# Second MLP of a mix-and-two-MLPs kernel: full-row matmuls exchanged for half-row ones, with two column blocks at a time

## The chip, the cores and the metric

One core of one Trainium2 chip runs the whole kernel. The metric is the device time of one execution in microseconds: the median of several runs, lower is better.

## The reference

There are 8192 tokens of 192 numbers. Step one mixes each token with the six before it, by softmax weights per head (8 heads, 7 taps). Step two is a gated MLP with 1536 hidden columns. Step three, the one that the change is about, is the second MLP:

```python
h = x @ w_in            # (8192, 192) @ (192, 2048)
g = h * np.cos(h)
return (g @ w_out)      # (8192, 2048) @ (2048, 192)
```

All is in float32. The kernel multiplies in the matrix engine's reduced float32 form and keeps accuracy by splitting a number in a rounded part (hi) and what the rounding left (lo); a product then takes three matmuls (hi x hi, hi x lo, lo x hi).

## The kernel before

The tokens are cut in 16 tiles of 512 (four groups of 128). All engines run their own instruction stream, with semaphores written by hand; the order of work on each engine is the order of the code. The first MLP runs over all 16 tiles, storing its result, transposed and split, in device memory; then the second MLP runs over the 16 tiles.

**First MLP.** The dimension of 192 doesn't fill 128 rows twice, so the first MLP works in half-row matmuls: one on rows 0 to 63 (top), one on rows 64 to 127 (bottom), issued in turn and accumulating into different banks. Per column block `up1` issues nine such pairs of 512 columns (line 811, in `up_half`), with gates in the top and values in the bottom, and `down1` five pairs (line 815). For this, `xS` holds the same numbers as `xT` with the two halves exchanged (two swap transfers per tile on SP, line 231, `swap_halves`).

**Second MLP.** Each tile has 16 column blocks of 128. For each block, in this order of engines:

- TensorE, `up2` (line 913) through `project_up` (line 794): five matmuls on all 128 rows, 512 columns each, into one bank of `up` (a ring of four banks).
- ScalarE, `turns_of` (line 456): h/2pi + 1/4 as a whole number; VectorE, `frac_of` (line 680): what is left; ScalarE, `cos_of` (line 461): the sine of it; VectorE, `prod_of` (line 687): times h; ScalarE, `hi_of` (line 467): the rounded part `gh`; GpSimd (line 350): the rest `gl`. All are on 128 x 512.
- TensorE, `down2` (line 841): for each group of 128 tokens, the group's `gl` and `gh` are the loaded weights, and the rows of w_out stream past: 192 columns (hi only, lines 856 and 858) and 384 columns (hi and lo beside each other, lines 855 and 859), into one bank of `acc` per token group.

`segment2` sets TensorE's order: up of block f + 5, then down of block f. At the end of a tile ScalarE copies the lo half of each bank (`output2_lo`, line 412), VectorE adds the halves (`output2_sum`, line 620), and SP stores the tile (`turn2`, line 291). SP loads the first MLP's result of the tile after next in one transfer (`load_y1`, line 239).

The weights of the second MLP are loaded in `load_w2` (lines 224 and 226, 12 transfers with rows of 512 numbers) once the first MLP's weights are split; SP goes on to a load of x (line 212) and the next swap behind it. They are split on ScalarE and GpSimd in the last two tiles of the first MLP. At the change from the first to the second MLP, `up2` of the first blocks stands between the last `down1`.

```python
hi = (acc[:, j, 0:2 * D], gh[:, r, tok], w)            # 384 columns
lo = (acc[:, j, 0:D], gl[:, r, tok], w[:, 0:D])        # 192 columns
```

Of the kernel before, what the change touches and what calls it, by code (L numbers as in the profile page):

```python
# [8 lines left out]
ALU = mybir.AluOpType  # L9
AX = mybir.AxisListType  # L10

P = 128
# [11 lines left out]
STEPS1 = TILES * F1  # L24
DB = D - P
HT = TJ * HEADS
EARLY = 3 * HT
LAG1, LAG2 = 3, 5
# [22 lines left out]
def mix_and_mlps(nc, x, w_gen, w_gate, w_val, w_out1, w_in, w_out2, out):  # L51
    with ExitStack() as ctx:
# [3 lines left out]
        def sem(name):  # L56
# [27 lines left out]
        w2h = sb("w2h", [P, F2 // CH, 2, CW], F32R)  # L84
        w2l = sb("w2l", [P, F2 // CH, 2, CW], F32R)
# [5 lines left out]
        hid = sb("hid", [P, RING, N], F32)  # L91
        turns = tapw[:, :, :].bitcast(I32).rearrange("p a k -> p (a k)")[:, 0:2 * N] \
            .rearrange("p (s n) -> p s n", s=2)
        gh = sb("gh", [P, RING, N], F32R)
# [8 lines left out]
        ylo = tap_a  # L103
# [42 lines left out]
        def w2_raw(c, q):  # L146
            o = (2 * c + q) * CW
            return raw[:, o:o + CW]
# [5 lines left out]
        w2_in = [sem(f"w2_in{c}") for c in range(F2 // CH)]  # L154
# [33 lines left out]
        acc_block = sem("acc_block")  # L188
        down_done = sem("down_done")
        ylo_done = sem("ylo_done")  # L190
# [7 lines left out]
        def _(sp):  # L198
# [65 lines left out]
            for c in range(F2 // CH):  # L264
                load_w2(c)
# [19 lines left out]
            def turn2(t, parity, fetch=True):  # L285

                if fetch:
                    sp.wait_ge(h_up, (t + 1) * F2)
                    load_y1(t + 2, parity)
                sp.wait_ge(acc_free, t * 4 + 4 * TILES + 8)  # L290
                sp.dma_start(out_v[t], ysum).then_inc(y_stored, 16)
# [10 lines left out]
        def _(pool):  # L302
# [37 lines left out]
            for c in range(F2 // CH):  # L340
                for q in range(2):
                    pool.wait_ge(w2_hi, 2 * c + q + 1)
                    nc.gpsimd.tensor_tensor(w2l[:, c, q, :], w2_raw(c, q), w2h[:, c, q, :],  # L343
                                            ALU.subtract).then_inc(w2_lo, 1)
            for c in range(F2 // CH):
                split_wo2_lo(c)
            with pool.Fori(0, TILES * F2 // RING) as i:
                for r in range(RING):
                    pool.wait_ge(hi2, i * RING + (r + 1))
                    nc.gpsimd.tensor_tensor(gl[:, r, :], hid[:, r, :], gh[:, r, :],  # L350
                                            ALU.subtract).then_inc(lo2, 1)
# [3 lines left out]
        def _(act):  # L355
# [10 lines left out]
            def split_w2_hi(c, q):  # L366
                act.wait_ge(w2_in[c], 3 * 16)
                nc.scalar.activation(w2h[:, c, q, :], w2_raw(c, q), ACT.Copy).then_inc(w2_hi, 1)  # L368
# [36 lines left out]
            def output2_lo(t):  # L405

                for j in range(TJ):
                    if j < TJ - 1:
                        act.wait_ge(acc_block, t * (TJ - 1) + (j + 1))
                    else:  # L410
                        act.wait_ge(down_done, (t + 1) * F2 + STEPS1)
                    nc.scalar.activation(ylo[:, j, :], acc[:, j, D:2 * D], ACT.Copy,
                                         scale=TWO_PI).then_inc(ylo_done, 1)
# [32 lines left out]
            def segment1_last(t, u, extra={}):  # L446
                for f in range(LAG1, F1):
                    step1(t, u, f, last=True, extra=extra.get(f))
                for j in range(LAG1):
                    step2_start(j)  # L450
                output1_copy(t)

            def turns_of(t, f):
                j = t * F2 + f
                act.wait_ge(h_up, j + 1)
                nc.scalar.activation(turns[:, f % 2, :], up[:, f % 4, :], ACT.Copy,  # L456
                                     bias=QUARTER).then_inc(turns_done, 1)

            def cos_of(j, f):
                act.wait_ge(frac_done, j + 1)  # L460
                nc.scalar.activation(hid[:, f % RING, :], hid[:, f % RING, :], ACT.Sin,  # L461
                                     scale=TWO_PI_BELOW).then_inc(cos_done, 1)

            def hi_of(j, f):
                act.wait_ge(prod2_done, j + 1)
                act.wait_ge(down_done, j + (STEPS1 - RING + 1))
                nc.scalar.activation(gh[:, f % RING, :], hid[:, f % RING, :], ACT.Copy).then_inc(hi2, 1)  # L467

            def step2(t, f):
                j = t * F2 + f  # L470
                turns_of(t, f)
                cos_of(j - 1, (f - 1) % F2)
                hi_of(j - 2, (f - 2) % F2)

            def step2_start(j):
                turns_of(0, j)
                if j >= 1:
                    cos_of(j - 1, j - 1)
                if j == 2:
                    hi_of(0, 0)  # L480
                    hi_of(1, 1)

            def segment2(t, last=False):
                for n in range(F2):
                    f = n + LAG2
                    if f < F2:
                        step2(t, f)
                    elif not last:
                        step2(t + 1, f - F2)
                if last:  # L490
                    j = TILES * F2
                    cos_of(j - 1, F2 - 1)
                    hi_of(j - 2, F2 - 2)
                    hi_of(j - 1, F2 - 1)
                output2_lo(t)
# [31 lines left out]
            segment1(TILES - 2, 0, extra={10: lambda: split_w2_hi(0, 0), 11: lambda: split_w2_hi(0, 1)},  # L527
                     then={0: lambda: split_w2_hi(1, 0), 1: lambda: split_w2_hi(1, 1)})
            segment1_last(TILES - 1, 1, extra={3: lambda: split_w2_hi(2, 0), 4: lambda: split_w2_hi(2, 1),
                                               6: lambda: split_w2_hi(3, 0), 7: lambda: split_w2_hi(3, 1),  # L530
                                               8: lambda: split_wo2(0), 9: lambda: split_wo2(1),
                                               10: lambda: split_wo2(2), 11: lambda: split_wo2(3)})
            step2_start(3)
            output1_hi_a(TILES - 1)
            step2(0, 4)
# [7 lines left out]
        def _(dve):  # L543
# [71 lines left out]
            def output2_sum(t):  # L615

                dve.wait_ge(y_stored, t * 16 + 16 * (TILES + 1))
                for j in range(TJ):
                    dve.wait_ge(ylo_done, t * TJ + (j + 1))
                    nc.vector.scalar_tensor_tensor(ysum[:, j, :], acc[:, j, 0:D], TWO_PI, ylo[:, j, :],  # L620
                                                   op0=ALU.mult, op1=ALU.add).then_inc(acc_free, 1)

# [45 lines left out]
            def segment1_last(t, u):  # L668
                for f in range(LAG1, F1):
                    step1(t, u, f, one_ahead=False, two_ahead=False)  # L670
                for j in range(LAG1):
                    step2_start(j)
                output1_sum(t)

            def frac_of(t, f):

                j = t * F2 + f
                r = f % RING
                dve.wait_ge(turns_done, j + 1)
                nc.vector.scalar_tensor_tensor(hid[:, r, :], up[:, f % 4, :], QUARTER,  # L680
                                               turns[:, f % 2, :], op0=ALU.add,
                                               op1=ALU.subtract).then_inc(frac_done, 1)

            def prod_of(j, f):
                r = f % RING
                dve.wait_ge(cos_done, j + 1)
                nc.vector.tensor_tensor(hid[:, r, :], hid[:, r, :], up[:, f % 4, :],  # L687
                                        ALU.mult).then_inc(prod2_done, 1)

            def step2(t, f):  # L690
                j = t * F2 + f
                dve.wait_ge(lo2, j - (RING - 1))
                frac_of(t, f)
                prod_of(j - 1, (f - 1) % F2)

            def step2_start(j):
                frac_of(0, j)
                if j >= 1:
                    prod_of(j - 1, j - 1)

            def segment2(t, last=False):
                for n in range(F2):
                    f = n + LAG2
                    if f < F2:
                        step2(t, f)
                    elif not last:
                        step2(t + 1, f - F2)
                if last:
                    prod_of(TILES * F2 - 1, F2 - 1)
                output2_sum(t)  # L710
# [66 lines left out]
            step2_start(3)  # L777
            output1_lo_a(TILES - 1)
            step2(0, 4)
# [7 lines left out]
        def _(pe):  # L787
            def project_up(dst, parity, wh, wl, q, f):

                c, cols = f // CH, slice(f % CH * P, (f % CH + 1) * P)  # L790
                passes = ((wh[:, c, q, cols], 0), (wl[:, c, q, cols], 0), (wh[:, c, q, cols], 1),
                          (wh[:, c, q + 1, cols], 2), (wl[:, c, q + 1, cols], 2))
                for n, (w, part) in enumerate(passes):
                    ins = nc.tensor.matmul(dst, w, xT[:, parity, part, :], start=n == 0,  # L794
                                           stop=n == len(passes) - 1)
                return ins

# [191 lines left out]
```

## Time and profile before

| what | value |
|---|---|
| median of 3 runs | 1256.52 us (1255.97 to 1258.06) |
| the profiled execution's own time | 1258.62 us |
| span in the profile | 1256.3 us, granted TensorE clock 0.995 on average |
| TensorE busy | 1221.3 us (97%), 9000 matmuls and 9000 weight loads |
| VectorE, ScalarE, GpSimd busy | 894.5, 749.8, 371.7 us |
| transfers | 69.18 MB, 55 GB/s on average |

How to read it: times are in microseconds from the first instruction; PE is TensorE's matmul, PEld its weight load, DVE VectorE, ACT ScalarE, POOL GpSimd, SP the engine whose queue issues the transfers. L with a number is a line of the kernel. Matmuls are pipelined, so that the records of consecutive ones overlap; starts tell more than lengths.

### The profile page before, as it was taken

Reading aid. Unit: us, or ns where it says so; the run is one execution under the profiler, and the core shown is the slowest. Engines: PE = TensorE matmul, PEld = TensorE weight load, DVE = VectorE, ACT = ScalarE, POOL = GpSimd, SP = SyncE. Lnnn points to the kernel's source line nnn. Section 1 sums busy time; section 2 is a strip of 40 time slices with the busy share of each in tenths; the row PEclk is TensorE's granted clock in tenths of the full one; section 3 lists DMA queues with packets and bytes.
Section 4 is the critical chain, followed back from the end, with each engine's and each line's share of the span. In section 5 each row is a group of like instructions: output and inputs, shape, how many; then the busy total and the mean of one; then the engine's idle time right before and its main releaser. Section 6 shows DMA issues by size and latency. Waiting matters only on the chain.

```text
span 1256.3 us, 24800 instructions
## 1 busy us (share of the span) xinstructions
PE 1221.3 (97%) x9000; PEld 1054.7 (84%) x9000; DVE 894.5 (71%) x1385; ACT 749.8 (60%) x1398; POOL 371.7 (30%) x295
## 2 busy tenths in 40 slices
PE   3889999999999999999999999999999999999998
PEld 2678888888888888888887999999999999999998
DVE  5897888888888888888767565566556555655664
ACT  2454444445444445444567777777777777777776
POOL 4200000000000000000134555555555555555555
PEclk9999999999999999999999999999999999999999
DMA  7515211222111222111401110110101001011100
GB/s 158 146 44 149 82 45 49 69 81 81 56 50 56 81 81 69 38 56 51 127 26 51 38 38 25 38 38 13 38 38 38 25 38 38 13 38 38 38 4 22
DMA packets 18491, 69.18 MB, mean 55 GB/s; under 512 B 1956, under 2 KB 5666, under 8 KB 18336
## 3 DMA queue, kind: packets, MB, share of 16 engines
q1 hardware_dynamic: 18464, 68.81, 17.9%
q8 instruction: 18, 0.29, 0.1%
q14 instruction: 9, 0.07, 0.0%
HBM read 37.34 MB, written 18.87 MB: 45 GB/s over the span
## 4 chain that ended last, share of the span: by engine, by line
PE 92%; DVE 4%; DMA 2%; issue 1%; ACT 1%; SPq 0%; DVEq 0%
PE up L811 29%; PE up L794 23%; PE acc L815 16%; PE acc L859 15%; PE acc L858 7%; DMA xS<-xT 1%; PE acc L855 1%; DVE gl L654 1%; DMA xs<-in_x_dram 1%; DVE hid L638 1%; PE up L867 1%; PE acc L856 0%; PE acc L940 0%; DVE tapw L731 0%; DVE tap_b L550 0%
## 5 line engine op out<-in xcount | busy, mean ns | idle before, releaser
L350 POOL TENSOR_TENSOR gl<-hid,gh 128x512 fp32r<-128x512 f32 x256 | 329.4, 1287 | 257.2 <-ACT gh L467 257.2
L680 DVE SCALAR_TENSOR_TENSOR hid<-up,tapw 128x512 f32<-128x512 f32 x256 | 177.0, 692 | 232.4 <-ACT tapw L456 226.2
L794 PE MATMUL up<-xT,w2h 128*128 128x512 f32 x768 | 259.9, 392 | 0.8 <-DVE hid L687 0.8
L456 ACT ACTIVATE tapw<-up 128x512 int32<-128x512 f32 x256 | 154.2, 603 | 153.5 <-PE up L794 153.4
L811 PE MATMUL up<-xS,w1h 64*128 64x512 f32 x1152 | 237.1, 388 | 2.6 <-DVE mixed L554 2.6
L423 ACT ACTIVATE hid<-up 128x512 f32<-128x512 f32 x192 | 114.9, 599 | 172.7 <-PE up L811 172.6
L436 ACT ACTIVATE gh<-hid 128x512 fp32r<-128x512 f32 x192 | 121.5, 633 | 148.7 <-DVE hid L638 148.6
L794 PE MATMUL up<-xT,w2l 128*128 128x512 f32 x512 | 200.7, 392 | 0.0
L811 PE MATMUL up<-xT,w1h 64*128 64x512 f32 x1152 | 196.2, 391 | 3.7 <-DVE hid L638 2.6
L815 PE MATMUL acc<-gh,wo 64*128 64x512 f32 x1152 | 196.5, 391 | 2.2 <-DVE y_a L597 2.2
L638 DVE TENSOR_TENSOR hid<-hid,up 128x512 f32<-128x512 f32 x192 | 131.3, 684 | 78.0 <-ACT hid L423 76.8
L343 POOL TENSOR_TENSOR w2l<-raw,w2h 128x512 fp32r<-128x512 f32 x8 | 10.4, 1298 | 569.2 <-ACT w2h L368 569.2
L687 DVE TENSOR_TENSOR hid<-hid,up 128x512 f32<-128x512 f32 x256 | 173.5, 678 | 0.3 <-ACT hid L461 0.2
L794 PEld LDWEIGHTS up<-xT,w2h 128*128 128x128 f32 x768 | 145.0, 189 | 25.3 <-issue 1.4
L811 PEld LDWEIGHTS up<-xS,w1h 64*128 64x128 f32 x1152 | 143.9, 185 | 25.2 <-DVE mixed L554 3.0
L461 ACT ACTIVATE hid<-hid 128x512 f32<-128x512 f32 x256 | 160.9, 629 | 0.3 <-DVE hid L680 0.2
L467 ACT ACTIVATE gh<-hid 128x512 fp32r<-128x512 f32 x256 | 160.7, 628 | 0.6 <-DVE hid L687 0.5
L654 DVE TENSOR_TENSOR gl<-hid,gh 128x512 fp32r<-128x512 f32 x192 | 141.6, 737 | 21.1 <-ACT gh L436 21.1
L811 PE MATMUL up<-xT,w1l 64*128 64x512 f32 x576 | 150.7, 390 | 5.9 <-DMA xS<-xT 5.9
L859 PE MATMUL acc<-w1l,gh 128*128 128x384 f32 x512 | 155.1, 360 | 0.0
L815 PE MATMUL acc<-gl,wo 64*128 64x512 f32 x768 | 151.1, 389 | 0.0
L811 PE MATMUL up<-xS,w1l 64*128 64x512 f32 x576 | 149.8, 388 | 0.0
(83 smaller groups left out, 1840.9 us busy)
## 6 DMA issues: line engine op xcount, KB each, us to landing
xs<-in_x_dram SPq DMA_DIRECT2D x14, 960.0 KB
xS<-xT SPq DMA_DIRECT2D x32, 384.0 KB, 4.9
first_mlp_out<-outs SPq DMA_DIRECT2D x16, 768.0 KB, 3.3
xT<-first_mlp_out SPq DMA_DIRECT2D x16, 768.0 KB, 4.3
out_dram<-outs SPq DMA_DIRECT2D x16, 384.0 KB, 2.3
xs<-in_moe_w_out_dram SPq DMA_DIRECT2D x1, 1536.0 KB, 8.9
tapw<-in_weight_gen_dram SPq DMA_DIRECT2D x1, 1456.0 KB, 11.0
raw<-in_moe_w_gate_dram SPq DMA_DIRECT2D x3, 384.0 KB, 11.1
```

The costliest lines, as they stand in the source:

```text
L350: nc.gpsimd.tensor_tensor(gl[:, r, :], hid[:, r, :], gh[:, r, :], ALU.subtract).then_inc(lo2, 1)
L456: nc.scalar.activation(turns[:, f % 2, :], up[:, f % 4, :], ACT.Copy, bias=QUARTER).then_inc(turns_done, 1)
L461: nc.scalar.activation(hid[:, f % RING, :], hid[:, f % RING, :], ACT.Sin, scale=TWO_PI_BELOW).then_inc(cos_done, 1)
L467: nc.scalar.activation(gh[:, f % RING, :], hid[:, f % RING, :], ACT.Copy).then_inc(hi2, 1)
L638: nc.vector.tensor_tensor(hid[:, r, :], hid[:, r, :], up[:, b, :], ALU.mult).then_inc(prod_done, 1)
L654: nc.vector.tensor_tensor(gl[:, r, :], hid[:, r, :], gh[:, r, :], ALU.subtract).then_inc(lo1, 1)
L680: nc.vector.scalar_tensor_tensor(hid[:, r, :], up[:, f % 4, :], QUARTER, turns[:, f % 2, :], op0=ALU.add, op1=ALU.subtract).then_inc(frac_ ...
L687: nc.vector.tensor_tensor(hid[:, r, :], hid[:, r, :], up[:, f % 4, :], ALU.mult).then_inc(prod2_done, 1)
L794: ins = nc.tensor.matmul(dst, w, xT[:, parity, part, :], start=n == 0, stop=n == len(passes) - 1)
L811: return nc.tensor.matmul(up[:, bank, :], w[rows, c, k, cols], x_part[rows, u, part, :], start=n == 0, stop=n == len(passes) - 1)
L815: return nc.tensor.matmul(acc[:, bank, :], lhs[rows, :], g[rows, :], start=start, stop=stop)
L859: ins = nc.tensor.matmul(*hi, start=False, stop=f == F2 - 1)
```

## The change

The second MLP takes the form of the first. Two column blocks (a step) are computed at once, one by the top rows and one by the bottom rows, in nine pairs of half-row matmuls of 512 columns, into two banks. The elementwise operations work on both banks in one instruction of 1024 columns each; GpSimd's stays at 512. `frac_of` and `cos_of` no longer use `hid` but a buffer of two steps (`fracs`). The down multiplies each token group in three passes of 192 columns (gh with the hi part, gh with the lo part, gl with the hi part), each a top and a bottom half-row matmul that add into two half sums in different banks; the halves are added at the end of the tile, two token groups per instruction. TensorE runs two steps ahead in place of five blocks. `load_w2` has 16 transfers with rows of 128 numbers, and `load_y1` loads `xS` too, in three transfers.

```diff
+TWOS = F2 // 2
-LAG1, LAG2 = 3, 5
+LAG1 = 3
+AHEAD = 2
...
-            def load_w2(c):
-                cols = slice(c * CW, (c + 1) * CW)
-                sp.dma_start(w2_raw(c, 0), w_in[0:P, cols]).then_inc(w2_in[c], 16)
-                for a in (0, DB):
-                    sp.dma_start(w2_raw(c, 1)[a:a + DB, :], w_in[P:D, cols]).then_inc(w2_in[c], 16)
+            def load_w2():
+                for n in range(2):
+                    for r in range(TWOS):
+                        cols = slice((2 * r + n) * P, (2 * r + n + 1) * P)
+                        sp.dma_start(w2_raw[n * DB:(n + 1) * DB, r, :, :],
+                                     w_in.rearrange("(k p) n -> p k n", k=KS)[:, :, cols]).then_inc(w2_in, 16)
...
             def load_y1(t, parity):
-                sp.dma_start(xT[:, parity, :, :].bitcast(F32).rearrange("p q n -> p (q n)"),
-                             y1_dram[t]).then_inc(y1_in[parity], 16)
+                y1 = y1_dram[t].rearrange("p (q n) -> p q n", q=3)
+                sp.dma_start(xT[:, parity, :, :].bitcast(F32), y1).then_inc(y1_in[parity], 16)
+                for to, of in ((slice(0, DB), slice(DB, P)), (slice(DB, P), slice(0, DB))):
+                    sp.dma_start(xS[to, parity, :, :].bitcast(F32), y1[of, :, :]).then_inc(y1_in[parity], 16)
...
+            def turns_of(j, r):
+
                 act.wait_ge(h_up, j + 1)
+                nc.scalar.activation(turns, two(up, r), ACT.Copy, bias=QUARTER).then_inc(turns_done, 1)
+
+            def hi_of(j, r):
+
+                act.wait_ge(prod2_done, j + 1)
+                act.wait_ge(down_done, j * 2 + (STEPS1 - 2))
+                nc.scalar.activation(two(gh, r), two(hid, r), ACT.Copy).then_inc(hi2, 1)
...
+            def step2(t, r, between=None):
+                j = t * TWOS + r
+                turns_of(j, r)
+                hi_of(j - 1, r - 1)
+                if between:
+                    between()
+                cos_of(j, r)
...
+            def prod_of(j, r):
+
+                if not (isinstance(j, int) and j < 2):
+                    dve.wait_ge(lo2, j * 2 - 2)
                 dve.wait_ge(cos_done, j + 1)
+                nc.vector.tensor_tensor(two(hid, r), fracs[:, r % 2, :, :], two(up, r), ALU.mult).then_inc(prod2_done, 1)
...
+            def down2_half(rows, f, j, g, w, start=False, stop=False):
+                dst = out_acc[j // 2 + (0 if rows is top else 2)][:, j % 2, :]
+                return nc.tensor.matmul(dst, g[rows, f % RING, j * P:(j + 1) * P], w[rows, :], start=start, stop=stop)
+
             def down2(t, f):
 
-                pe.wait_ge(lo2, t * F2 + (f + 1))
+                if f % 2 == 0:
+                    pe.wait_ge(hi2, t * TWOS + (f // 2 + 1))
                 if f % CH == 0:
                     pe.wait_ge(wo2_lo, f // CH + 1)
...
                 for j in range(TJ):
...
+                    if f == 0 and j % 2 == 0:
+                        pe.wait_ge(acc_free, t * 2 + (4 * TILES + 3 + j // 2))
+                    start = f == 0 and j % 2 == 0
+                    down2_half(top, f, j, gh, wh, start=start)
+                    down2_half(bottom, f, j, gh, wh, start=start)
+                    down2_half(top, f, j, gh, wl)
+                    down2_half(bottom, f, j, gh, wl)
+                pe.wait_ge(lo2, t * F2 + (f + 1))
+                for j in range(TJ):
+                    stop = f == F2 - 1 and j % 2 == 1
+                    down2_half(top, f, j, gl, wh, stop=stop)
+                    ins = down2_half(bottom, f, j, gl, wh, stop=stop)
+                    if f == F2 - 1 and j == 1:
+                        ins.then_inc(acc_half, 1)
                 ins.then_inc(down_done, 1)
...
+            def up2(t, u, r):
+                j = t * TWOS + r
+                if r == 0:
+                    pe.wait_ge(y1_in[u], (t - u) * 24 + 48)
...
+                    pe.wait_ge(prod2_done, j - 1)
+                pe.wait_ge(w2_lo, r + 1)
+                w = (w2h[:, r, :, :], w2l[:, r, :, :])
+                b = r % 2 * 2
+                for n in range(PASSES):
+                    up_half(top, b, u, w, slice(0, P), n)
+                    ins = up_half(bottom, b + 1, u, w, slice(0, P), n)
+                ins.then_inc(h_up, 1)
 
             def segment2(t, u, last=False):
 
-                for n in range(F2):
-                    f = n + LAG2
-                    if f < F2:
-                        up2(t, u, f)
+                for r in range(TWOS):
+                    if r + AHEAD < TWOS:
+                        up2(t, u, r + AHEAD)
                     elif not last:
-                        up2(t + 1, 1 - u, f - F2)
-                    if n == 1:
-                        down2(t, 0)
-                    if n >= 1:
-                        down2(t, n)
+                        up2(t + 1, 1 - u, r + AHEAD - TWOS)
+                    down2(t, 2 * r)
+                    down2(t, 2 * r + 1)
```

At the end of a tile, ScalarE copies the bottom half sums in two operations and VectorE adds the top ones in two; both stand between `frac_of` and `prod_of` (VectorE) or `hi_of` and `cos_of` (ScalarE) of the next tile's second step. At the change of MLP the last output of the first MLP stands there in the same way.

## Rows read from the trace of the kernel before

**Rows 1.** The page: busy time per engine, chain by engine, and code fetches

```profile
PE 1221.3 (97%) x9000; PEld 1054.7 (84%) x9000; DVE 894.5 (71%) x1385; ACT 749.8 (60%) x1398; POOL 371.7 (30%) x295
...
q8 instruction: 18, 0.29, 0.1%
...
PE 92%; DVE 4%; DMA 2%; issue 1%; ACT 1%; SPq 0%; DVEq 0%
```

**Rows 2.** Chain in order of time: start, us, what; change of MLP, second MLP

```profile
661.06 1.36 PE up L794 x5
662.42 1.35 PE acc L815 x10
...
709.38 2.28 PE up L794 x10
745.98 2.28 PE up L794 x10
```

**Rows 3.** One tile of the second MLP: busy time and count by engine, clock, transfers

```profile
709.38:745.98 36.60, 36.60 (x210) 33.24 (x209) 21.70 (x37) 26.85 (x54) 20.59 (x16) 1.00 0.10 33
```

**Rows 4.** Timeline of a second-MLP block's down: start, length, engine, line, operation

```profile
900.20 0.25 PE L858 MATMUL acc<-w1h,gl 128*128 128x192 f32 x1
900.20 0.19 PEld L859 LDWEIGHTS acc<-w1h,gh 128*128 128x128 f32 x1
900.29 0.36 PE L859 MATMUL acc<-w1h,gh 128*128 128x384 f32 x1
900.31 0.19 PEld L858 LDWEIGHTS acc<-w1h,gl 128*128 128x128 f32 x1
...
900.49 0.25 PE L858 MATMUL acc<-w1h,gl 128*128 128x192 f32 x1
```

**Rows 5.** Chain in order of time, first MLP: one up, one down

```profile
657.89 2.04 PE up L811 x18
659.93 1.13 PE acc L815 x10
```

**Rows 6.** Timeline, first MLP, weight loads of half-row pairs with nothing ahead

```profile
572.78 0.30 PEld L815 LDWEIGHTS acc<-gh,wo 64*128 64x128 f32 x4
...
573.94 0.19 PEld L811 LDWEIGHTS up<-xT,w1h 64*128 64x128 f32 x2 [0.17 <-DVE hid L638]
574.05 0.19 PEld L811 LDWEIGHTS up<-xT,w1l 64*128 64x128 f32 x2
```

**Rows 7.** Groups by line and shape: count, busy us, mean ns, idle before, releasers

```profile
L680 DVE SCALAR_TENSOR_TENSOR hid<-up,tapw 128x512 f32<-128x512 f32 x256 | 177.0, 692 | 232.4 <-ACT tapw L456 226.2 <-POOL gl L350 6.0
L620 DVE SCALAR_TENSOR_TENSOR outs<-acc,tap_a 128x192 f32<-128x192 f32 x64 | 18.4, 351 | 3.7 <-ACT tap_a L412 3.7
...
L456 ACT ACTIVATE tapw<-up 128x512 int32<-128x512 f32 x256 | 154.2, 603 | 153.5 <-PE up L794 153.4
L412 ACT ACTIVATE tap_a<-acc 128x192 f32<-128x192 f32 x64 | 15.9, 336 | 2.6 <-PE acc L859 2.6
```

**Rows 8.** Timeline of SP: first and last of the 12 loads of the weights

```profile
100.39 0.37 SPq L224 DMA_DIRECT2D raw<-in_moe_w_in_dram  x1
...
107.67 0.60 SPq L226 DMA_DIRECT2D raw<-in_moe_w_in_dram  x1
```

**Rows 9.** Transfers by issue: count, size of one, median us to landing

```profile
raw<-in_moe_w_gate_dram SPq DMA_DIRECT2D x3, 384.0 KB, 11.1
raw<-in_moe_w_val_dram SPq DMA_DIRECT2D x3, 384.0 KB, 12.6
raw<-in_moe_w_out_dram SPq DMA_DIRECT2D x3, 384.0 KB, 13.5
```

**Rows 10.** Timeline: a wait for a swap; two places at the change of MLP

```profile
120.46 0.50 PE L811 MATMUL up<-xT,w1l 64*128 64x512 f32 x1 [1.60 <-DMA xS<-xT]
...
663.37 1.92 DVE L654 TENSOR_TENSOR gl<-hid,gh 128x512 fp32r<-128x512 f32 x1 [2.08 <-ACT gh L436]
...
673.57 0.50 PE L794 MATMUL up<-xT,w2h 128*128 128x512 f32 x1 [0.76 <-DVE hid L687]
```

**Rows 11.** One line's instructions, lengths min/median/max: warm-up matmuls on one identity

```profile
L940 PEld LDWEIGHTS acc<-ident x40: 186/264/333, 16.3 to 23.5; 128*128 128x128 f32 x40
```

More of the change, by code:

```diff
@@ L483, in segment2, with two @@
-            def segment2(t, last=False):
-                for n in range(F2):
-                    f = n + LAG2
-                    if f < F2:
[L487 to L495, printed above, removed]
+            def two(ring, r):
+                return ring[:, r % 2 * 2:r % 2 * 2 + 2, :]
@@ new lines, in step2 @@
+            def step2(t, r, between=None):
[5 more added lines that the diff above has]
+                cos_of(j, r)
+            def segment2(t, last=False):
+                for r in range(AHEAD, TWOS):
+                    step2(t, r)
+                if not last:
+                    step2(t + 1, 0)
+                    step2(t + 1, 1, between=lambda: output2_copy(t))
+                else:
+                    hi_of(t * TWOS + TWOS - 1, TWOS - 1)
+                    output2_copy(t)
@@ L670, in segment1_last, with two, frac_of @@
                     step1(t, u, f, one_ahead=False, two_ahead=False)
[L671 to L678, printed above, removed]
+            def two(ring, r):
+                return ring[:, r % 2 * 2:r % 2 * 2 + 2, :]
+            def frac_of(j, r):
                 dve.wait_ge(turns_done, j + 1)
-                nc.vector.scalar_tensor_tensor(hid[:, r, :], up[:, f % 4, :], QUARTER,
-                                               turns[:, f % 2, :], op0=ALU.add,
+                nc.vector.scalar_tensor_tensor(fracs[:, r % 2, :, :], two(up, r), QUARTER, turns, op0=ALU.add,
@@ new lines, in step2 @@
+            def step2(t, r, between=None):
+                j = t * TWOS + r
+                frac_of(j, r)
+                if between:
+                    between()
+                prod_of(j, r)
+            def segment2(t, last=False):
+                for r in range(AHEAD, TWOS):
+                    step2(t, r)
+                if not last:
+                    step2(t + 1, 0)
+                    step2(t + 1, 1, between=lambda: output2_sum(t))
+                else:
+                    output2_sum(t)
@@ L787, in _ @@
         def _(pe):
[L788 to L796, printed above, removed]
@@ L814, in down_half, with up_half @@
+            PASSES, XT_PASSES = len(top_passes), 4
+            def up_half(rows, bank, u, w, cols, n):
+                x_part, part, low, k = (top_passes if rows is top else bottom_passes)[n]
+                return nc.tensor.matmul(up[:, bank, :], w[low][rows, k, cols], x_part[rows, u, part, :],
+                                        start=n == 0, stop=n == PASSES - 1)
             def down_half(rows, bank, lhs, g, start, stop):
@@ L888, in up1 @@
                 b = 2 * pair_of(u, f)
[L889 removed]
+                w, cols = (w1h[:, f // CH, :, :], w1l[:, f // CH, :, :]), slice(f % CH * P, (f % CH + 1) * P)
+                for n in range(PASSES):
                     if f == 0 and n == XT_PASSES:
                         pe.wait_ge(swap_in[u], (t - u) * 16 + 32)
[L892 removed]
+                    if f == TPOS and not last and n == PASSES - 1:
                         pe.wait_ge(prod_done, k)
                         pe.wait_ge(att, (t + 2) * ATT_OPS)
[L895 to L896 removed]
+                    gate = up_half(top, b, u, w, cols, n)
+                    val = up_half(bottom, b + 1, u, w, cols, n)
                 gate.then_inc(gate_up, 1)
```

186 lines of the change are left out of this document (55 added, 131 removed).

## The prediction

> **What bounds the kernel now.** I read the page's busy shares first: TensorE is busy 97% of the span, the next engine 71% [rows 1]. Busy time of overlapping matmuls says little of pace, so next came the chain of waits: 92% of it is TensorE [rows 1], and in the second MLP it repeats one pattern 15 times at steps of 36.60 us [rows 2]; such a stretch measured by itself shows TensorE without a gap, the clock at 1.00 and no other engine above 26.85 us [rows 3]. So the second MLP runs at TensorE's pace: 16 tiles, each 8 pairs of column blocks, 36.60 / 8 = 4.575 us per pair of blocks. The question is only what TensorE needs for a pair of blocks afterwards, so I went into one block by the timeline.
>
> There the reader should look at the weight loads (PEld), not only at the matmuls [rows 4]. A 192-column matmul starts at 900.20, and the load for the 384-column one behind it starts with it. That 384-column matmul is shown from 900.29, yet the load that follows it, which in this stream starts with the matmul ahead of it, comes only at 900.31, and the next matmul at 900.49. So the short matmul held its place 0.11 us, not the 192 / 2.4 = 80 ns that its columns need, and the 384-column one 0.18 us. All four short ones of the block do this (load to load 0.11 us in each). I read it as: a 128-column load takes 0.11 us, one load can be ahead, and no matmul can follow another faster. A 512-column matmul hides its load: five in 1.14 us, 0.228 each [rows 2].
>
> For half-row pairs the same can be seen in the first MLP. Normally a pair of 512 columns takes 2.04 / 9 = 0.2267 us, the two loads hidden [rows 5]. Where the engine had nothing to hide them behind (after a wait, and after the transposes), the second pair of loads starts 0.11 us after the first: 573.94 to 574.05; and four loads span 0.30 us, which is 0.11 plus one load's 0.19 [rows 6]. So two half-row loads run beside each other, but each pair of them still takes 0.11 us.
>
> **The change, part by part.**
> *Up.* Nine half-row pairs for two blocks replace ten full passes: 9 x 0.2267 = 2.04 us against 2 x 1.14 = 2.28. Gain 0.24 us per pair of blocks.
> *Down.* Per token group, one 384- and one 192-column matmul (0.29 us from 900.20 to 900.49 [rows 4]; per block 4.575 / 2 - 1.14 = 1.1475) become three half-row pairs of 192 columns with six loads. By columns nothing changes, 3 x 192 = 384 + 192. By loads it does: before, one long matmul hid one of two loads, now every pass is a short one. Twelve pairs x 0.11 = 1.32 us per block, 2.64 per pair of blocks against 2 x 1.1475 = 2.295. Loss 0.345. The bounds of a pass: below, its columns with the overhead of a 512-column pair, 0.080 + (0.2267 - 0.2133) = 0.0933 us; above, the two loads one after the other, 0.22. I take 0.11, because the half-row pairs of rows 6 are this very operand form; read to 0.01 us in several places it lies within about 0.107 to 0.113. Break-even is (4.575 - 2.04) / 24 = 0.1056 us.
> *A pair of blocks*: 2.04 + 2.64 = 4.68, that is +0.105; x 128 = **+13.4 us**.
> A rule speaks the other way. The Trainium skill, page "TensorE: Matmul & The Clock Gate", section "Back-to-back issue gap", gives columns / 2.4 + 2.5 ns, 82.5 ns for a pass of 192; by it, as an estimate, the down would take 24 x 0.0825 = 1.98 us and the change would save 71 us. The rows show 0.11 for the short matmul and 0.2267 rather than 0.216 for 512 columns, so the sum goes by the rows; the first rival is that case, worked out from rows.
>
> *Elementwise on 1024 columns.* ScalarE's 0.603 at 512 and 0.336 at 192 columns give by their slope about 1.03 at 1024 (I take 1.05 for all three); VectorE's 0.692 and 0.351 give 1.24 [rows 7]. GpSimd's 16 operations in 20.59 us, 1.287 each [rows 3], stay. Busy per pair of blocks: ScalarE 3.15, VectorE 2.48, GpSimd 2.57, all below 4.68. The chain turns, frac, cos, prod is 4.6 us plus four hand-offs, taken at 0.1 as an estimate: 5.0. TensorE needs its result (the banks of two steps before) only after two down parts and one up part, 2.64 + 2.04 + 2.64 = 7.3 us. Cost nothing; cover 2.3 us; without it a step is late by the excess. The round-off parts come at about 6.0 + 1.3 and + 2.6; the down of that step starts at 9.4 and its third passes wait 0.9 more: covered by 3.
> *Tile change.* The two copies and two sums stand between frac and prod of the next tile's second step and make prod some 1.2 us late, inside the same cover; the banks come free (0.5 + 0.55 us after the first half is done) during the up part of 2.04 us that follows. Nothing, as before.
> *SP.* load_y1 issues three transfers for one, some 0.9 us in place of 0.33, a whole tile ahead of their use; the store behind them waits for the sums anyway. Nothing. GpSimd's and ScalarE's weight splits shrink (384 for 512 columns), off the path.
> *Loading the second MLP's weights.* 12 issues become 16, and rows of 2 KB become 512 B. The issues took 100.39 to 108.27 us, late ones 0.60 each [rows 8]; 16 take 9.5, so the x load, the next swap and the y1 store behind them on SP move by up to 1.6. That swap is waited for already: TensorE idles 1.60 us until 120.46 [rows 10]. How long 512 B rows take isn't shown; the output weights (768 B rows, 384 KB) landed in 13.5 us where the gate weights (2 KB rows, 384 KB) took 11.1 and the value weights 12.6 [rows 9]. Between 0 and 5 us (the load's 8 us of issue grown by half, plus the 1.6), I take **+1.5**, the issue bound.
> *Change of MLP.* Before, three exchanges of full-row up and half-row down cost 1.36 and 1.35 in place of 1.14 and 1.13 [rows 2, 5], 1.3 us, and a wait of 0.76 for prod follows [rows 10]. Both go. New: VectorE is late there (its last gl of the first MLP holds it from 663.37 for 1.92 [rows 10]), so prod of step 0 ends about 0.7 us after TensorE is free; the copies of the first MLP's last output stand behind two wide operations, and the first down waits for them about 1.2; the next down, behind the output's other copies, 0.9. 2.8 - 2.1 = **+0.7**, between -2 and +4.
> *The end.* After the last up only 5.3 us of down lie ahead of the last step's down, whose input takes 5.6 us plus hand-offs and then 2.6 on GpSimd: about 1.1 us of waiting. The last copy and sum grow from 0.336 + 0.351 to 0.50 + 0.555 [rows 7]: 0.4. **+1.5**, between 0 and 3.
> Sum 13.4 + 1.5 + 0.7 + 1.5 = +17.1. The profiled execution took 1258.62 us (span 1256.3, 2.3 around it), 2.1 above the median of three, so 1275.7 on its own scale and 1256.5 + 17.1 = **1273.6** against the median.
>
> **Rivals.**
> *Columns set the pace* (ends faster). If the 0.11 is a peculiarity of a long matmul behind a short one, a pass takes 0.0933: 2.04 + 2.24 = 4.28, -0.295 x 128 = -37.8, plus the 3.7 of single costs: 1222. For it: the matmul rows alone, which show the long one starting 0.09 after the short. Against: the loads of rows 4 and 6. It decides from 0.1056 us downwards. Chance 0.12.
> *Repeated weights are loaded once.* gh meets wh and then wl; if the second load were left out, two passes with one load take 0.187, plus 0.11 for gl: four groups 1.19 per block, 4.41 per pair of blocks, -20 + 3.7: 1240. Against: the 40 matmuls on one identity show 40 loads [rows 11]. 0.02.
> *The chain of elementwise work becomes the pace.* If VectorE's wide operations waited for GpSimd's 1.29 us ones each time before both of its steps, 5.0 + 2.6 = 7.6 would just pass the 7.3; at half a microsecond a step that is 64 + 17 us: 1337. Against: of frac's 232.4 us of idle time now, over 256 of them, 226.2 end with ScalarE [rows 7]. 0.03.
> *A load can't run beside a matmul on its own rows.* Then 0.11 + 0.08 per pass: 24 x 0.19 = 4.56, +2.03 x 128 = 260: 1533. Against: rows 4, where load and matmul of all rows start together. 0.01. The Trainium skill says so ("TensorE: Matmul & The Clock Gate", "What overlaps and what doesn't": loads overlap only where the row group differs); the trace disagrees, load at 900.20 beside matmul at 900.20.
>
> **How the numbers follow.** My case has 0.82. Within it the pass may be 0.107 to 0.113 (-9.2, +9.2) and the single costs sum to between -2 and +12: from 1256.5 + 13.4 - 9.2 - 2 = 1259 to 1256.5 + 13.4 + 9.2 + 12 = 1291. One more cost lies at the upper end: TensorE's code grows 2.5-fold in the second MLP (13 to 33 matmuls a block); 18 code fetches of 16 KB are seen [rows 1], each taking 1.1 us (0.1% of 16 engines' span over 18); if the loop waited for one at each of its seven turns, that would add 8. Both extremes together are unlikely: 1260 to 1288. The lower end is chosen to leave out both faster rivals, 0.14. A measurement tells about 0.2%, 2.5 us, from no change; the low end of my case touches that: faster 0.14, same 0.03, slower 0.83.
>
> **What would show it.** Right: tiles of about 37.4 us; 18 up matmuls in 2.04; in the down, loads every 0.11 in pairs and 24 pairs in 2.64; TensorE without waits inside a tile. Wrong: pairs at 0.093 (tiles of 34.3), loads fewer than matmuls, or VectorE's prod named as what TensorE waits for in every step.

## The result and the profile after

The changed kernel takes **1300.02 us** (median of 4 runs, 1298.12 to 1304.21) against 1256.72 of the kernel before: ratio 1.0348, 95% interval 1.0319 to 1.0376. That is 43.3 us slower. The forecast was slower by 17.1, range 1260 to 1288: the sign and the mechanism in TensorE's down were right, the size was not. The profiled execution took 1298.12 us; its span is 1296.1.

From the page of the changed kernel: engines, code fetches, the chain by engine, and four groups (count | busy us, mean ns | idle time before).

```profile
PE 1244.9 (96%) x14120; PEld 1116.0 (86%) x14120; DVE 873.9 (67%) x1097; ACT 719.9 (56%) x982; POOL 366.7 (28%) x295
...
q8 instruction: 88, 1.44, 0.5%
...
PE 44%; issue 30%; POOL 19%; DVE 3%; DMA 2%; ACT 1%; POOLq 1%; SPq 0%; DVEq 0%
...
L687 DVE TENSOR_TENSOR hid<-tapw,up 128x1024 f32<-128x1024 f32 x128 | 156.4, 1222 | 139.8 <-ACT tapw L477 130.1
L679 DVE SCALAR_TENSOR_TENSOR tapw<-up,tapw 128x1024 f32<-128x1024 f32 x128 | 156.8, 1225 | 139.2 <-ACT tapw L465 139.2
...
L465 ACT ACTIVATE tapw<-up 128x1024 int32<-128x1024 f32 x128 | 131.1, 1024 | 172.1 <-PE up L796 172.1
...
L828 PE MATMUL acc<-w1h,gh 64*128 64x192 f32 x2048 | 138.3, 269 | 0.6 <-DVE y_b L601 0.6
```

Against [rows 1]: 14120 matmuls and as many loads (9000 each before), 88 code fetches (18 before), the elementwise engines a little less busy. The chain now names GpSimd and "issue". Taken alone it would send the reader to GpSimd, which is idle 72% of the span; the experiments below show that it is a bystander. Stretches tell more. First, eight steps of the second MLP away from the turns of TensorE's loop (busy time and count of PE, PEld, DVE, ACT, POOL; clock; transfers):

```profile
832.00:869.87 37.87, 37.87 (x532) 36.86 (x531) 20.16 (x18) 25.03 (x27) 20.38 (x16) 1.00 0.16 45
```

Eight steps take 37.87 us (36.60 before, [rows 3]), 4.734 each in place of 4.575, with TensorE busy throughout and the granted clock at 1.00. One step in the timeline (start, length, engine, line, operation):

```profile
834.01 0.44 PE L796 MATMUL up<-xT,w2h 64*128 64x512 f32 x2
...
836.09 1.06 PE L828 MATMUL acc<-w1h,gh 64*128 64x192 f32 x16
836.96 0.63 PE L828 MATMUL acc<-w1h,gl 64*128 64x192 f32 x8
...
838.75 0.44 PE L796 MATMUL up<-xT,w2h 64*128 64x512 f32 x2
```

From start to start the up takes 2.08 us and the down 2.66. The last 16 of the down's 24 pairs take 1.79 us, 0.112 each. Next, what TensorE waited for in the whole run (total us, times, longest):

```profile
PE up L796 <- issue: 14.9, 6, 2.7
...
PE up L796 <- DMA xS<-xT: 7.4, 2, 4.3
```

The first line is new: six waits of 2.3 to 2.7 us that no semaphore explains. They stand at the first up after every second tile, where TensorE's loop jumps back; the timeline there (start, length, engine, line, operation, idle time before):

```profile
746.24 0.50 PE L828 MATMUL acc<-w1l,gl 64*128 64x192 f32 x6
749.12 0.79 PE L796 MATMUL up<-xT,w2h 64*128 64x512 f32 x2 [2.38 <-issue]
749.68 0.66 PE L796 MATMUL up<-xT,w2l 64*128 64x512 f32 x2
```

The second line of the list above is the wait for the swaps of the first MLP. The one of tile 2, 1.60 us before [rows 10], is now 3.05. Ahead of it on SP, the 16 loads of the second MLP's weights take 11.76 us to issue (the 12 before: 7.88 [rows 8]):

```profile
98.09 11.76 SPq L233 DMA_DIRECT2D raw<-in_moe_w_in_dram  x16
...
119.61 0.50 PE L796 MATMUL up<-xT,w1l 64*128 64x512 f32 x1 [3.05 <-DMA xS<-xT]
```

After two of these waits the matmuls are slow as well: the granted clock (after busy times and counts) is 0.60 behind the first turn and 0.65 behind the swap of tile 2. It is 1.00 behind the other five turns, and in the kernel before behind its swap of tile 2.

```profile
749.10:753.00 3.90, 3.88 (x24) 3.36 (x26) 0.60 (x1) 0.07 (x1) 0.00 (x0) 0.60 0.28 105
119.60:123.60 4.00, 3.99 (x24) 3.16 (x26) 1.80 (x3) 1.23 (x2) 0.00 (x0) 0.65 0.00 0
```

So there were three things to test: what paces a step, what the waits at the turns are, and what the longer wait at tile 2 is. The theory was: a pass of the down lasts as long as its pair of weight loads; the turns fetch code again; the transfers of the second MLP's weights hold up the swap.

### The profile page after: what moved, and what is told of

Its sections match the earlier page's. It is cut to its first block, busy times and chain, and to the rows that moved or that the text cites. A ratio compares the mean times of both kernels' runs of the same rounds, so it can differ in the third digit from the quotient of the medians.

```text
span 1296.1 us, 34055 instructions
## 1 busy us (share of the span) xinstructions
PE 1244.9 (96%) x14120; PEld 1116.0 (86%) x14120; DVE 873.9 (67%) x1097; ACT 719.9 (56%) x982; POOL 366.7 (28%) x295
## 4 chain that ended last, share of the span: by engine, by line
PE 44%; issue 30%; POOL 19%; DVE 3%; DMA 2%; ACT 1%; POOLq 1%; SPq 0%; DVEq 0%
PE up L796 28%; POOL gl L359 19%; PE acc L800 15%; DMA xS<-xT 1%; DVE hid L639 1%; DVE gl L655 1%; PE up L858 1%; DMA xs<-in_x_dram 1%; PE acc L933 0%; POOLq L355 0%; ACT hid L432 0%; DVE tapw L724 0%; DVE tap_b L551 0%; DVE tap_a L551 0%; ACT tapw L515 0%
## 5 line engine op out<-in xcount | busy, mean ns | idle before, releaser
L687 DVE TENSOR_TENSOR hid<-tapw,up 128x1024 f32<-128x1024 f32 x128 | 156.4, 1222 | 139.8 <-ACT tapw L477 130.1
L679 DVE SCALAR_TENSOR_TENSOR tapw<-up,tapw 128x1024 f32<-128x1024 f32 x128 | 156.8, 1225 | 139.2 <-ACT tapw L465 139.2
L465 ACT ACTIVATE tapw<-up 128x1024 int32<-128x1024 f32 x128 | 131.1, 1024 | 172.1 <-PE up L796 172.1
L445 ACT ACTIVATE gh<-hid 128x512 fp32r<-128x512 f32 x192 | 121.5, 633 | 148.9 <-DVE hid L639 148.8
L639 DVE TENSOR_TENSOR hid<-hid,up 128x512 f32<-128x512 f32 x192 | 131.5, 685 | 83.4 <-ACT hid L432 82.4
L477 ACT ACTIVATE tapw<-tapw 128x1024 f32<-128x1024 f32 x128 | 135.9, 1062 | 39.4 <-DVE tapw L679 39.4
L796 PE MATMUL up<-xS,w2h 64*128 64x512 f32 x768 | 157.3, 387 | 0.0
L796 PE MATMUL up<-xT,w2h 64*128 64x512 f32 x768 | 142.6, 399 | 15.2 <-issue 14.9
L828 PE MATMUL acc<-w1h,gh 64*128 64x192 f32 x2048 | 138.3, 269 | 0.6 <-DVE y_b L601 0.6
L828 PE MATMUL acc<-w1l,gh 64*128 64x192 f32 x2048 | 138.2, 269 | 0.4 <-ACT gh L471 0.4
L828 PEld LDWEIGHTS acc<-w1h,gh 64*128 64x128 f32 x2048 | 135.4, 187 | 2.9 <-DVE y_b L601 1.1
```

The source lines that it names most:

```text
L465: nc.scalar.activation(turns, two(up, r), ACT.Copy, bias=QUARTER).then_inc(turns_done, 1)
L477: nc.scalar.activation(frac, frac, ACT.Sin, scale=TWO_PI_BELOW).then_inc(cos_done, 1)
L639: nc.vector.tensor_tensor(hid[:, r, :], hid[:, r, :], up[:, b, :], ALU.mult).then_inc(prod_done, 1)
L679: nc.vector.scalar_tensor_tensor(fracs[:, r % 2, :, :], two(up, r), QUARTER, turns, op0=ALU.add, op1=ALU.subtract).then_inc(frac_done, 1)
L687: nc.vector.tensor_tensor(two(hid, r), fracs[:, r % 2, :, :], two(up, r), ALU.mult).then_inc(prod2_done, 1)
L796: return nc.tensor.matmul(up[:, bank, :], w[low][rows, k, cols], x_part[rows, u, part, :], start=n == 0, stop=n == PASSES - 1)
```

## The experiments

**The loop written out.**

```diff
-            with pe.Fori(0, PAIRS - 1) as i:
+            for i in range(PAIRS - 1):
                 segment2(i * 2, 0)
                 segment2(i * 2 + 1, 1)
```

> The changed kernel with TensorE's loop over pairs of tiles of the second MLP written out, so that TensorE never jumps back there. Theory (code): the six waits of 2.6 to 2.9 us at every second tile, which the chain calls issue, are the first code of the loop being fetched again after each jump; they go, 6 x 2.7 = 16 us, and with the slow matmuls behind one of them some 18: 1282 us, 34 GB-free of any other difference, steps inside a tile still 4.73 us. Rival (data): the waits are for the three transfers of the first MLP's result, or for banks, and only happen to fall on every second tile; then they stay and the time is 1300 us.

(The words "34 GB-free" in it are a slip and mean nothing.) Measured: 1282.01 us, ratio to before 1.0207 (1.019 to 1.0224). The waits at the turns are gone, 18.0 us in medians (17.7 by the two ratios to the kernel before), and a step is unchanged. From its page, its waits, and eight steps of it:

```profile
q8 instruction: 78, 1.28, 0.4%
```

```profile
PE up L796 <- DMA xS<-xT: 8.6, 2, 4.4
```

```profile
830.00:867.87 37.87, 37.87 (x532) 34.94 (x530) 20.60 (x18) 25.09 (x27) 20.43 (x17) 1.00 0.18 54
```

The list of waits has no line "PE up <- issue" left. The transfers of the first MLP's result and the banks are the same, so the rival (data) falls. The wait shown is that for the swaps; it stays. Code fetches are nearly as many, 78: straight code has to be fetched too, but without anyone waiting for it. So it is the jump that costs, not the amount.

That the waits at the jumps are waits for code, the trace shows as well, because it has a time for every fetch. Between 730 and 1189 us the kernel before has none: its loop stays loaded. The changed kernel has 59 in that stretch, ten in each turn of the loop, and the written-out one 51:

```profile
q8 instruction: 59, 0.97, 0.9%
...
q8 instruction: 51, 0.84, 0.8%
```

At each of the six jumps a fetch starts 0.2 to 0.3 us before TensorE runs dry, and the first matmul behind the jump starts 2.6 to 2.9 us after that fetch did. The first jump: fetch at 746.41 (0.88 us long), TensorE idle from 746.74, matmul at 749.12.

**The same in the kernel before** (the same edit).

> The kernel before with the same loop written out. Theory (code): its loop is short enough to stay loaded (no code fetches between 730 and 1190 us, no waits at the turns), so writing it out changes nothing: 1256.7 us within 2.5. Rival: a jump costs TensorE something in either kernel, or straight code runs better by itself; then 1250 us or less.

Measured: 1254.74 us, ratio 0.9998 (0.9988 to 1.0008): no change. Its code fetches go from 18 to 38, which costs nothing.

```profile
q8 instruction: 38, 0.62, 0.2%
```

**Half the columns moved.** In the written-out kernel:

```diff
-                return nc.tensor.matmul(dst, g[rows, f % RING, j * P:(j + 1) * P], w[rows, :], ...
+                return nc.tensor.matmul(dst[:, 0:96], g[rows, f % RING, j * P:(j + 1) * P], w[rows, 0:96], ...
```

> The written-out changed kernel whose down moves 96 columns in every pass in place of 192: half of each token's output is left out. Theory (loads): a pass lasts as long as its pair of 128-column loads, 0.112 us; half the columns change nothing: the same step of 4.73 us and the time of the written-out kernel (about 1282) within 3. Rival (columns): a pass is paced by its columns; a step falls by 24 x 0.04 = 0.96 us, 123 us in all. Rival (issue): four instructions of some 28 ns each set the pass; then nothing changes either, which the next run tells apart.

Measured: 1283.55 us in one run, 1.5 above the written-out kernel. Here the chain stays on TensorE and shows the two parts of a step (start, us, what, count of matmuls):

```profile
802.82 2.14 PE up L796 x18
804.96 2.61 PE acc L828 x48
807.57 2.14 PE up L796 x18
```

The timeline gives the pace inside the down, again of its last 16 pairs:

```profile
805.62 0.61 PE L828 MATMUL acc<-w1l,gl 64*128 64x96 f32 x8
...
807.41 0.46 PE L796 MATMUL up<-xT,w2h 64*128 64x512 f32 x2
```

They take 1.79 us, 0.112 each, as with 192 columns, though 96 columns need only 40 ns at 2.4 GHz: columns don't pace the down. The step is 4.75 us (4.73 with 192 columns).

**Half the weights loaded.** In the written-out kernel:

```diff
-                return nc.tensor.matmul(dst, g[rows, f % RING, j * P:(j + 1) * P], w[rows, :], ...
+                return nc.tensor.matmul(dst[0:DB, :], g[rows, f % RING, j * P:j * P + DB], w[rows, :], ...
```

> The written-out changed kernel whose down loads 64 tokens in place of 128 as weights in every pass, with as many instructions and 192 columns moved: the output of half of the tokens is left out. Theory (loads): a 64-column load takes some 0.056 us, half of 0.112, and the pass becomes paced by its columns, 0.093 us: a step falls by 24 x 0.019 = 0.45 us to 4.28, 57 us in all, to about 1225. Rivals (columns, issue): columns and instructions are as many, so the time stays about 1282.

Measured: **1216.17 us** in one run, 66 us less than the written-out kernel with exactly as many instructions and moved columns. Eight steps, and in the timeline one pair of the shorter loads and the last 16 pairs of a down:

```profile
800.00:833.76 33.76, 33.76 (x534) 30.30 (x532) 20.60 (x19) 25.10 (x26) 20.41 (x17) 1.00 0.21 59
```

```profile
803.80 0.13 PEld L828 LDWEIGHTS acc<-w1l,gh 64*64 64x64 f32 x2
...
804.74 0.52 PE L828 MATMUL acc<-w1l,gl 64*64 64x192 f32 x8
...
806.15 0.42 PE L796 MATMUL up<-xT,w2h 64*128 64x512 f32 x2
```

A step takes 4.22 us, and the 16 pairs 1.41, 0.088 each in place of 0.112. Neither columns nor the number of instructions paces the changed kernel's down; the length of the load does. Nor does the amount of output, which this run halves like the one with 96 columns. That columns (0.080) are what holds the pair at 0.088 is likely, but no run shows it. GpSimd is as busy per tile as before (20.41 us in 33.76, 20.43 in 37.87), so it wasn't the bound that the chain made of it.

**The weights of the second MLP loaded late**, in the written-out kernel:

```diff
-            load_w2()
             turn(1, 0)
...
             turn(TILES - 4, 1)
+            load_w2()
```

> The written-out changed kernel with the 16 transfers of the second MLP's weights issued some ten tiles later, where the queue is quiet. Theory: these transfers, ahead of the swap of tile 2 in the queue, cause most of TensorE's wait there (4.6 us in the written-out kernel, 3.4 in the changed one, 2.0 before) and the slow matmuls behind it; the wait falls under 1 us and the time by about 4 us to 1278. Rival: the load of x ahead of the swap sets that wait; it stays, and the time is 1282.

Measured: 1274.09 us, ratio 1.0132 (1.0115 to 1.0149), 7.9 less than with the early load in medians and 9.4 by the ratios, about twice what was expected. Of the two waits for swaps one is left, that of the start:

```profile
PE up L796 <- DMA xS<-xT: 4.3, 1, 4.3
```

The wait of tile 2 goes altogether, with the part of it that the kernel before has too, and with the slow matmuls behind it. (In the profiled run of the written-out kernel it was 4.22 us, longer than the changed kernel's 3.05. The expectation's 4.6, 3.4 and 2.0 are the idle times of the weight loads, not of the matmuls.)

**The up alone.** The changed kernel with its loop, and the down of before, on all rows (384 and 192 columns, one bank per token group, sums taken accordingly):

```diff
-                    down2_half(top, f, j, gh, wh, start=start)
-                    down2_half(bottom, f, j, gh, wh, start=start)
-                    down2_half(top, f, j, gh, wl)
-                    down2_half(bottom, f, j, gh, wl)
+                    hi = (acc[:, j, 0:2 * D], gh[:, f % RING, tok], w)
+                    lo = (acc[:, j, 0:D], gl[:, f % RING, tok], wh)
...
```

> The changed kernel (loop kept) with the down of the kernel before: two matmuls on all rows per token group, 384 and 192 columns; the up stays in half-row pairs. Theory: the up is the half of the change that gains, but going between half-row and full-row matmuls costs 0.22 us each time (1.36 and 1.35 in place of 1.14 and 1.13 at the change of MLP before), twice a step: 2.04 + 2.295 + 0.44 = 4.775 us, so 1256.7 + 25.6 + about 5 of single costs = 1287; the code of the loop is short enough again and the waits at its turns are gone. Rival (no price for the exchange inside the loop): 4.335 us a step, 1231.

Measured: 1280.12 us in one run, 7 below the expected: the steps cost what was expected, the 5 us of single costs didn't show. The exchange between half-row and full-row matmuls shows in every step of the timeline:

```profile
800.28 0.36 PE L851 MATMUL acc<-w1h,gh 128*128 128x384 f32 x1
800.57 0.50 PE L796 MATMUL up<-xT,w2h 64*128 64x512 f32 x2
800.91 0.39 PE L796 MATMUL up<-xT,w2l 64*128 64x512 f32 x2
...
802.52 0.39 PE L796 MATMUL up<-xS,w2l 64*128 64x512 f32 x1
802.84 0.36 PE L850 MATMUL acc<-w1l,gl 128*128 128x192 f32 x1
803.03 0.36 PE L851 MATMUL acc<-w1l,gh 128*128 128x384 f32 x1
```

The first full-row matmul starts 0.32 us after the last half-row one (0.23 otherwise), the second 0.19 after it (0.09 otherwise), and the first pair of the up holds 0.34 (0.23 otherwise), 0.29 us after the start of the full-row matmul ahead of it (0.20 otherwise). Eight steps take 38.06 us, 4.757 each, 0.42 above the 4.335 of the parts (0.44 was expected):

```profile
800.00:838.06 38.06, 38.06 (x275) 31.22 (x273) 20.69 (x19) 25.08 (x27) 20.37 (x16) 1.00 0.19 52
```

So the two halves of the change can't be mixed: the gain of the up (0.24) is less than the exchange. There are no waits at the turns here, and 20 code fetches, none of them between 730 and 1189 us, with a loop about half as long as the changed kernel's. The other engines' code is nearly that of the changed kernel, so the 59 fetches of that stretch are TensorE's.

**A longer loop in the kernel before.**

```diff
-            with pe.Fori(0, PAIRS - 1) as i:
-                segment2(i * 2, 0)
-                segment2(i * 2 + 1, 1)
+            with pe.Fori(0, 2) as i:
+                for n in range(3):
+                    segment2(i * 6 + 2 * n, 0)
+                    segment2(i * 6 + 2 * n + 1, 1)
+            segment2(TILES - 4, 0)
+            segment2(TILES - 3, 1)
             segment2(TILES - 2, 0)
```

> The kernel before with TensorE's loop of the second MLP over six tiles in place of two, two turns in place of seven, and the last four tiles written out; the work is the same. A turn of that loop is about 6 x 16 x 13 x 2 = 2500 instructions, somewhat more than the 2100 of the changed kernel's loop. Theory (length of the loop's code): at the one jump back TensorE waits some 2.7 us, as in the changed kernel, and the code fetches grow by some ten more than the longer code alone needs; the time is 1259. Rival (form): such waits come with half-row matmuls, not with the length; then no wait at the jump, 1256.5.

Measured: 1257.3 us in one run. There is now a wait at the jump, which its short loop doesn't have, and the code fetches are 41:

```profile
890.68 0.49 PE L794 MATMUL up<-xT,w2h 128*128 128x512 f32 x1 [0.41 <-issue]
```

```profile
q8 instruction: 41, 0.67, 0.2%
```

The length of the loop makes the fetch, with full-row matmuls too; but the wait is 0.41 us, not 2.4. So the expectation held in kind and failed in size. The trace shows where the difference lies: a fetch starts at 888.16, and the first matmul behind the jump follows 2.52 us later, nearly as in the changed kernel (2.6 to 2.9), but TensorE still had 2.1 us of matmuls to do when the fetch started, and in the changed kernel 0.2 to 0.3. Why so little is left there is open; the changed kernel uses up its code faster (132 matmuls and loads in 4.73 us against 26 in 2.29), but no run separates that from the rest.

**A version built on the load theory.** Written out, weights loaded late, the up as changed, and the down as in the first MLP: what is loaded are the weights of w_out, what is moved are the 512 columns of g. The sums come out with dimensions on the rows; half-row transposes turn them back in the next tile.

```diff
+                a_hi, b_both, a_lo = w[:, 0:P], w[:, P:2 * P], w[:, 2 * P:]
+                h, l = gh[:, f % RING, :], gl[:, f % RING, :]
+                down_half(top, 0, a_hi, h, start, False)
+                down_half(bottom, 1, a_hi, h, start, False)
...
+                    down2(t, 2 * r)
+                    if r == 1 and t > 0:
+                        turn_out(t - 1)
+                    down2(t, 2 * r + 1)
```

> A version built on the load theory: written out, weights loaded late, up as changed, but the down as in the first MLP: w_out is what is loaded (five half-row pairs per block) and the 512 columns of g are moved, so that every load is hidden; the output comes out with dimensions on the rows and is turned back by 16 half-row transposes per tile, three steps into the next tile. Theory (loads): a pass of 512 columns takes 0.2267, a step 2.04 + 2 x 5 x 0.2267 = 4.31 us, 34 us less than before; the transposes cost 0.55 us per tile (9 us), the end 2, the late weights give 2 back: 1232. Rival (columns): the down has as many columns per block as before and as changed (5 x 512 against 12 x 192, more even), so that it gains nothing on the written-out kernel's step of 4.73 and the transposes come on top: 1285.

Measured: **1234.39 us**, ratio to the kernel before 0.9823 (0.9806 to 0.984): faster than both. One tile, and the transposes with what stands behind them:

```profile
800.00:835.17 35.17, 35.17 (x324) 33.67 (x322) 21.46 (x21) 26.09 (x29) 20.35 (x16) 1.00 0.19 58
```

```profile
847.81 0.44 PE L882 MATMUL up<-ident,y_b 64*128 64x64 f32 x8
848.03 0.96 PE L822 MATMUL acc<-gh,w1h 64*128 64x512 f32 x6
848.82 0.64 PE L822 MATMUL acc<-gl,w1h 64*128 64x512 f32 x4
849.32 0.50 PE L818 MATMUL up<-xT,w2h 64*128 64x512 f32 x2
```

A tile takes 35.17 us with its transposes, against 36.60 before and 37.87 as changed. The rival of this run was badly stated: by columns it would have been slower than the written-out kernel (5 x 512 against 12 x 192 per block). With the weights loaded late in both, it is 40 us faster (1274.09). Against the kernel before, part of its 23 us is the late load, which that kernel was not given in any run.

## Why the prediction was right or wrong

**Right: what paces the down.** The step "every pass is a short one", with a pass as long as its pair of loads, held. Half the columns changed nothing, half the load took 0.51 us off a step. Both rivals on the faster side (columns set the pace, repeated weights loaded once) fell: the loads are as many as the matmuls. The formula of the Trainium skill (TensorE: Matmul & The Clock Gate, section "Back-to-back issue gap") that spaces matmuls by their columns, and that the prediction set aside, would have a pass of 96 columns shorter than one of 192; the run with 96 shows both at the load's pace. The same section calls it the gap of a single matmul by itself, too small for short matmuls because it leaves out the load, so it was no rule against the forecast.

**Right: the elementwise work.** Operations on 1024 columns take 1.22 us on VectorE and 1.02 to 1.06 on ScalarE (1.24 and 1.05 taken), and inside a tile TensorE waits for none of them.

**Mis-sized: the step, +20.3 in place of +13.4.** A step took 4.734 us in place of 4.68: 0.159 above before, x 128 = 20.3. Of the excess of 6.9, some 2.3 lie in the down (2.66 in place of 2.64, the pairs at 0.112, within the stated 0.107 to 0.113) and some 4.6 in the up, which took 2.08 in place of 2.04 and had no bounds in the forecast. A difference of two nearly equal sums magnifies such an error: 1% of the step is half of the term.

**Wrong: the code fetch, which is the step that failed.** The prediction saw that TensorE's code grows 2.5-fold and that fetches show in the page, but it priced a wait at the length of one fetch, 1.1 us, put "if the loop waited for one" at the far end of the range with 8 us, and left it out of the sum. The length was right (0.9 to 1.4 us in the loop), the price was not: the first matmul comes 2.6 to 2.9 us after the fetch's start. The runs show 2.3 to 2.7 us of idle time six times (seven turns, six jumps back) and slow matmuls behind the first of them: 18.0 us in all, by writing the loop out. Without them the time, 1282, lies inside the range. It was the case that came, not an extreme one. What the prediction could have read but didn't: in the kernel before, 18 fetches of 16 KB serve the whole run and none falls between 730 and 1189 us, so its loop stays loaded; whether a loop 2.5 times as long still does was the question, and nothing in the profile said yes.

**Mis-sized: the weights' transfers, +1.5.** The "issue bound" had 16 issues take 9.5 us; at the 0.60 each of its own rows, four more make 10.3, and they took 11.76. The wait for the swap of tile 2 grew from 1.60 to 3.05 us, and slow matmuls followed (some 1.4 us lost, 4.0 at a clock of 0.65): some 3 us in the profiled runs. Loading the weights late is worth 7.9 in the written-out kernel, of which the kernel before could have some 2 too, as an estimate from its wait of 1.60. So between 3 and 6 us, above the value taken and around the upper bound of 5 that the prediction gave.

**Not settled: the change of MLP and the end, +2.2 together.** What is left of the 43.3 is 43.3 - 20.3 - 18.0 - (3 to 6), between -1 and 2. That this is near 2.2 shows little: the waits that were to make the sum are smaller. At the change TensorE waits 0.3 us for prod and 0.6 for the first MLP's output (0.7, 1.2 and 0.9 expected). At the end it waits 0.42 for gh and 0.21 for gl (1.1 expected), and the copies and sums stand behind them:

```profile
1288.55 1.14 PE L828 MATMUL acc<-w1l,gh 64*128 64x192 f32 x16 [0.42 <-ACT gh L471]
1289.90 0.69 PE L828 MATMUL acc<-w1l,gl 64*128 64x192 f32 x8 [0.21 <-POOL gl L359]
1291.74 0.87 ACT L421 ACTIVATE tap_a<-acc 128x384 f32<-128x384 f32 x2 [3.25 <-PE acc L828]
1292.34 1.02 DVE L622 SCALAR_TENSOR_TENSOR outs<-acc,tap_a 128x384 f32<-128x384 f32 x2 [4.94 <-ACT tap_a L421]
```

One rival's sum is off: the 1533 us of "a load can't run beside a matmul on its own rows" adds the 17.1 of the forecast, 13.4 of which its 260 already replaces; it should be 1520. This touches no chance and not the range.

## What to carry to other kernels

Before cutting a matmul in shorter ones, find in the timeline what a weight load takes by itself (here 0.11 us for 128 columns, 0.18 us of matmul beside it hid it and 0.08 didn't) and count how many loads are left without a long matmul beside them; if the operands can change places, load the one that leaves 512 columns to move. Look at code as at data: when an edit multiplies the instructions of a loop, compare the fetches in the page, and try the loop written out, which cost nothing here. And read a chain that names an engine idle most of the time as a question, not an answer: shorten the suspect by itself.

## What was not expected of the hardware

A jump back in a long loop costs TensorE 2.3 to 2.7 us of idle time in the changed kernel and 0.41 in the kernel before with a loop of similar length; in both the first matmul comes 2.5 to 2.9 us after a fetch starts, and what differs is the work that TensorE still has by then. Straight code of the same total costs nothing, though it is fetched nearly as often (78 fetches against 88). An exchange between half-row and full-row matmuls costs some 0.2 us each way, 0.42 per step. And half-row loads issued in pairs hold 0.112 us per pair in step after step, 2% more than the 0.110 read from the few that stood alone.
